# Block attention and MoE on one core: up products by seven block products, units of 768 tokens, down products interleaved with the next step's

## What was changed

The MoE loops are turned inside out: three units of 768 tokens, in each 16 steps (expert, pair of hidden groups), so 48 steps written out without loops. A step's up product is a 2 by 2 block product: depth halves of 256, two groups of 128 hidden columns, two halves of 384 tokens. It is computed by seven products of sums of blocks. GpSimd forms the weight sums and splits all seven in every step, so weights are loaded, summed and split again for each unit. Sums of x are made by GpSimd (the first unit's within attention, later ones in step 8 of the unit before); their hi and lo parts come from GpSimd in the first unit, and from ScalarE and VectorE in the last step of a unit for the next. ScalarE copies three partial sums out of PSUM, VectorE adds three quarters of h. A down tile takes both groups (6 matmuls), goes to one of two banks, and is multiplied by its gate and added to the total by VectorE in every step. ScalarE and GpSimd no longer write hi and lo of x for each pair of heads.

```diff
-    UNIT = 384
+    HT = 384
+    UNIT = 2 * HT
...
+    ALL = UNITS * STEPS
...
+        A11, A12, A22, S1, S2, S3, S4 = range(7)
+        B11, B21, T2, T3, T1, B22, T4 = range(7)
+        PRODUCT = {1: (A11, B11), 2: (A12, B21), 6: (S2, T2), 7: (S3, T3), 5: (S1, T1), 3: (S4, B22), 4: (A22, T4)}
...
+            def split_w1(s):
+                n = s % 2
+                raw = w1_raw[n]
+                pool.wait_ge(w1_loaded[n], 16 * (s // 2 + 1))
+                nc.gpsimd.tensor_tensor(raw[:, 4, :, :], raw[:, 0, :, :], raw[:, 3, :, :], ALU.add).then_inc(w1_summed, 1)
+                nc.gpsimd.tensor_tensor(raw[:, 6, :, :], raw[:, 1, :, :], raw[:, 0, :, :], ALU.subtract).then_inc(w1_summed, 1)
...
+                nc.gpsimd.tensor_tensor(raw[:, 5, :, :], raw[:, 4, :, :], raw[:, 1, :, :], ALU.subtract).then_inc(w1_summed, 1)
...
+                nc.gpsimd.tensor_tensor(raw[:, 7, :, :], raw[:, 2, :, :], raw[:, 5, :, :], ALU.subtract).then_inc(w1_summed, 1)
...
+                    pool.wait_ge(y_fill, 2 * (s - 1))
...
+                nc.gpsimd.tensor_scalar(w1_hi[n][:, :, :, :], raw[:, 1:8, :, :], 1.0, 1.0, ALU.mult, ALU.mult).then_inc(w1_split, 1)
+                pool.wait_ge(w1_split, s + 1)
+                nc.gpsimd.tensor_tensor(w1_lo[n][:, :, :, :], raw[:, 1:8, :, :], w1_hi[n][:, :, :, :].bitcast(F32),
+                                        ALU.subtract).then_inc(w1_ready, 1)
+
+            def split_w2(s):
...
+                    pool.wait_ge(down_done, TILES * (s - 1))
+                nc.gpsimd.tensor_scalar(w2_hi[n][:, :, :], w2_raw[n][:, :, :], 1.0, 1.0, ALU.mult, ALU.mult).then_inc(w2_split, 1)
+                pool.wait_ge(w2_split, s + 1)
+                nc.gpsimd.tensor_tensor(w2_lo[n][:, :, :], w2_raw[n][:, :, :], w2_hi[n][:, :, :].bitcast(F32),
+                                        ALU.subtract).then_inc(w2_ready, 1)
...
+            split_w1(0)
+            spread_inverse(PAIRS - 1, 1)
+            split_w2(0)
+            for s in range(1, ALL):
+                split_w1(s)
+                split_w2(s)
+                if s % STEPS == STEPS // 2 and s < ALL - STEPS:
+                    sum_blocks(s // STEPS + 1)        # four sums of 768 elements a partition
...
+            def keep(s, n):
+                act.wait_ge(x_fill, 4 * s + n + 1)
...
+                nc.scalar.copy((s1, u2, u4)[n][:, :], banks[:, X_UP[s % 2], 0:HT]).then_inc(kept, 1)
...
+            def add_quarter(s, q):
...
+                nc.vector.tensor_tensor(out[:, :], banks[:, bank, 0:HT], keeps[:, :], ALU.add).then_inc(c_done, 1)
...
+            for s in range(1, ALL):                    # VectorE
+                last = s % STEPS == STEPS - 1 and s + 1 < ALL
+                add_tile(s - 1, 0)
+                if last:
+                    next_lo(s, B11)
+                add_quarter(s, "11")
+                add_tile(s - 1, 1)
...
+            def product(s, p):
...
+                bank, done = (Z_UP, z_fill) if p == 2 else (Y_UP, y_fill) if p in (7, 4) else (X_UP[n], x_fill)
+                opens = p in (1, 2, 7)
+                for c in range(KC):                    # KC = 2
+                    for i, (x, y) in enumerate(((w1_hi, xc_lo), (w1_lo, xc_hi), (w1_hi, xc_hi))):
+                        last = nc.tensor.matmul(banks[:, bank, 0:HT], x[n][:, a, c, :], y[:, b, c, :],
+                                                start=opens and c == 0 and i == 0, stop=c == KC - 1 and i == 2,
+                                                skip_group_check=True)
+                last.then_inc(done, 1)
...
+            def down(s, i):
...
+                for g in range(2):
+                    for j, (x, y) in enumerate(((h_lo, w2_hi), (h_hi, w2_lo), (h_hi, w2_hi))):
+                        last = nc.tensor.matmul(banks[:, DOWN_BANK[n % 2], :], x[m][:, 2 * g + half, at:at + P], y[m][:, g, :],
+                                                start=g == 0 and j == 0, stop=g == 1 and j == 2)
+                last.then_inc(down_done, 1)
...
+            for s in range(1, ALL):                    # TensorE
+                product(s, 1)
+                down(s - 1, 0)
+                product(s, 2)
+                product(s, 6)
+                down(s - 1, 1)
+                product(s, 7)
+                product(s, 5)
+                down(s - 1, 2)
+                down(s - 1, 3)
+                product(s, 3)
+                down(s - 1, 4)
+                product(s, 4)
+                down(s - 1, 5)
+            for i in range(TILES):
+                down(ALL - 1, i)
```

More of the change, by code:

```diff
@@ L89, in place_buffer @@
             return end
-        GROUP_BYTES = 4 * 2 * BANK
-        lo_at = shared + GROUPS * GROUP_BYTES
         probs = [None] * CHUNKS
[L95 to L101, removed]
+        RAW_BYTES = 4 * 8 * 2 * P
+        top = w_at = shared + RAW_BYTES + 4 * 2 * BANK
+        zone = []
@@ L117, in block_attention_moe @@
-            assert top <= zone + GROUPS * GROUP_BYTES
-        top = lo_at + GROUPS * GROUP_BYTES
+        v_split_at = top
+        for r in range(2):
+            top = place_buffer("v_split", r, top)
+        probs_at = top
+        for c in range(CHUNKS):
+            shape = [P, 2, (c + 1) * P] if c < FULL else [P, 1, QW]
+            probs[c], top = place(f"probs{c}", shape, F32, top)
+        inv_wide, top = place("inv_wide", [P, FULL, 2, D], F32, top)
+        x_moved_at = top
+        x_moved, top = place("x_moved", [P, S], F32, top)
@@ L127, in block_attention_moe, with place_raw @@
[L127 to L130, removed]
+        w1_raw, w2_raw, w1_hi, w1_lo, w2_hi, w2_lo = ([None, None] for _ in range(6))
+        def place_raw(n, at):
+            w1_raw[n], at = place(f"w1_raw{n}", [P, 8, KC, P], F32, at)
+            w2_raw[n], at = place(f"w2_raw{n}", [P, 2, BANK], F32, at)
+            return at
@@ new lines, in block_attention_moe @@
+        assert top <= zone[1]
+        top = place_raw(1, zone[1])
+        s1, top = place("s1", [P, HT], F32, top)
+        u2, top = place("u2", [P, HT], F32, top)
+        c11, top = place("c11", [P, HT], F32, top)
+        assert top <= v_split_at
+        assert place_w2(0, v_split_at) <= probs_at
+        assert place_w1(1, probs_at) <= x_moved_at
+        top = place_w2(1, x_moved_at)
+        h_hi, h_lo = [None, None], [None, None]
+        for n in range(2):
+            h_hi[n], top = place(f"h_hi{n}", [P, 4, HT], F32R, max(top, pT_at))
+            h_lo[n], top = place(f"h_lo{n}", [P, 4, HT], F32R, top)
@@ L174, in block_attention_moe @@
         x_scaled = sem("x_scaled")
[L175 to L183, removed]
+        xt_ready = sem("xt_ready")
+        xc0_hi = sem("xc0_hi")
+        xc0_ready = sem("xc0_ready")
+        xc_hi_done = sem("xc_hi_done")
+        xc_ready = sem("xc_ready")
+        w1_loaded = [sem(f"w1_loaded{n}") for n in range(2)]
+        w2_loaded = [sem(f"w2_loaded{n}") for n in range(2)]
+        w1_summed = sem("w1_summed")
+        w1_split = sem("w1_split")
+        w1_ready = sem("w1_ready")
+        w2_split = sem("w2_split")
+        w2_ready = sem("w2_ready")
+        x_fill = sem("x_fill")
+        y_fill = sem("y_fill")
+        z_fill = sem("z_fill")
+        kept = sem("kept")
+        c_done = sem("c_done")
+        hi_done = sem("hi_done")
+        lo_done = sem("lo_done")
         down_done = sem("down_done")
         tile_added = sem("tile_added")
-        out_written = sem("out_written")
+        out_written = [sem(f"out_written{t}") for t in range(TILES)]
         EXPS = 2 * FULL + 1
@@ L276, in _, with store @@
                 load_next(2 * i + 1, 1)
[L277 to L292, removed]
+            load_w1(0)
+            load_w2(0)
+            sp.wait_ge(scores_ready, CHUNKS * PAIRS)
+            load_w1(1)
+            load_w2(1)
+            def store(u):
+                for i, t in enumerate(TILE_ORDER):
+                    sp.wait_ge(tile_added, TILES * (STEPS * (u + 1) - 1) + i + 1)
+                    sp.dma_start(out_d[:, u * TILES + t, :], total[:, t, :]).then_inc(out_written[t], 16)
+            for s in range(2, ALL):
+                sp.wait_ge(w1_ready, s - 1)
+                load_w1(s)
+                sp.wait_ge(w2_ready, s - 1)
+                load_w2(s)
+                if s % STEPS == 2 and s > STEPS:
+                    store(s // STEPS - 1)
+            store(UNITS - 1)
+            for done in out_written:
+                sp.wait_ge(done, 16 * UNITS)
         @block.gpsimd
@@ new lines, in first_blocks @@
+            def first_blocks(t):
+                if t == 4:
+                    pool.wait_ge(x_scaled, 2)
+                    first_hi(B11)
+                    first_lo(B11)
+                elif t == 6:
+                    pool.wait_ge(x_scaled, 4)
+                    first_hi(B21)
+                    first_lo(B21)
+                elif t == 8:
+                    pool.wait_ge(x_scaled, 6)
+                    sum_block(0, T1)
+                elif t == 9:
```

(298 more changed lines are left out.)

346 lines of the change are left out of this document (179 added, 167 removed).

## What the kernel has to compute

```python
def _attn_ref(q, k, v):                      # 4 batches, 8 heads, 576 positions, head size 64
    scores = scale * np.matmul(q, k.transpose(0, 1, 3, 2))
    mask = block_i >= block_j                # causal by blocks of 64
    scores = np.where(mask, scores, -1000000000.0)
    attn = softmax(scores)
    return np.matmul(attn, v)
...
def _moe_ref(x, domain_probs, w1, w2):       # x 2304 x 512, E = 4, w1 4 x 512 x 1024, w2 4 x 1024 x 512
    p = domain_probs / (domain_probs.sum(-1, keepdims=True) + 1e-09)
    for e in range(E):
        h = np.maximum(x @ w1[e], 0.0)
        out += p[:, e:e + 1] * (h @ w2[e])
```

## Baseline

| | |
|---|---|
| median of 3 runs | 1009.63 us (1008.25 to 1010.11) |
| the profiled execution's own time | 1009.3 us |
| its span in the profile | 1007.4 us |
| PE busy | 991.5 us, 98% |
| PE weight loads (PEld) busy | 897.0 us |
| DVE busy | 338.9 us, 34% |
| ACT busy | 267.9 us, 27% |
| POOL busy | 258.6 us, 26% |
| chain that ended last, by line | up matmuls (L730) 40%, down matmuls (L818) 39% |
| matmuls, L730 and L818 | 2304 and 1728 |
| GB/s in total | 37 |

### Its profile

The page is one execution under the profiler, slowest core; times in us unless marked ns, Lnnn a source line. Parts: engine busy times, 40 slices in busy tenths (PEclk is TensorE's granted clock), DMA queues, the critical chain, the costliest instruction groups (busy, mean ns, idle before and its releaser), DMA issues.

```text
span 1007.4 us, 15825 instructions
## 1 busy us (share of the span) xinstructions
PE 991.5 (98%) x5608; PEld 897.0 (89%) x5608; DVE 338.9 (34%) x629; ACT 267.9 (27%) x691; POOL 258.6 (26%) x245
## 2 busy tenths in 40 slices
PE   8999999899999999999999999999999999999998
PEld 7888888789999999999999999999999999999997
DVE  5999999742212221222122212221222112221221
ACT  6999989711111111111111111111111111111110
POOL 6788887680000008200000081000001810000000
PEclk9999999999999999999999999999999999999999
DMA  4322223130000003100000031000000200000000
GB/s 153 101 77 75 87 77 121 43 126 1 1 0 0 0 0 105 63 1 0 0 0 0 0 125 42 0 0 0 0 0 0 83 0 31 31 1 31 31 31 32
DMA packets 14274, 36.98 MB, mean 37 GB/s; under 512 B 1712, under 2 KB 1712, under 8 KB 14256
## 3 DMA queue, kind: packets, MB, share of 16 engines
q1 hardware_dynamic: 14256, 36.74, 11.0%
HBM read 32.02 MB, written 4.72 MB: 36 GB/s over the span
## 4 chain that ended last, share of the span: by engine, by line
PE 85%; ACT 7%; DVE 4%; issue 3%; POOL 1%; DVEq 0%; ACTq 0%; POOLq 0%
PE banks L730 40%; PE banks L818 39%; ACT probs L420 3%; PE banks L692 2%; PE banks L674 2%; DVE x_sum L534 1%; PE banks L711 1%; DVE neg_max L507 1%; ACT x_moved L432 1%; ACT pT_hi L426 1%; ACT x_hi L437 1%; PE banks L785 1%; DVE pT_lo L524 1%; PE banks L723 1%; DVE x_sum L543 0%
## 5 line engine op out<-in xcount | busy, mean ns | idle before, releaser
L818 PE MATMUL banks<-w_hi,h 128*128 128x512 f32 x1152 | 385.9, 389 | 1.4 <-DVE h L567 1.4
L567 DVE SCALAR_TENSOR_TENSOR h<-banks,h 128x384 fp32r<-128x384 f32 x192 | 106.9, 557 | 635.9 <-ACT h L449 635.9
L449 ACT ACTIVATE h<-banks 128x384 fp32r<-128x384 f32 x192 | 94.3, 491 | 697.3 <-PE banks L730 697.3
L730 PE MATMUL banks<-x_lo,w_hi 128*128 (+1 forms) x768 | 260.1, 339 | 1.5 <-POOL w_lo L376 1.5
L730 PE MATMUL banks<-x_hi,w_lo 128*128 (+1 forms) x768 | 259.8, 338 | 0.0
L730 PE MATMUL banks<-x_hi,w_hi 128*128 (+1 forms) x768 | 259.7, 338 | 0.0
L818 PEld LDWEIGHTS banks<-w_hi,h 128*128 128x128 f32 x1152 | 216.0, 188 | 39.3 <-DVE h L567 1.8
L818 PE MATMUL banks<-w_lo,h 128*128 128x512 f32 x576 | 224.1, 389 | 0.0
L373 POOL TENSOR_SCALAR w_hi<-w_raw 128x1024 fp32r<-128x1024 f32 x32 | 33.5, 1046 | 502.1 <-PE banks L818 500.6
L730 PEld LDWEIGHTS banks<-x_lo,w_hi 128*128 128x128 f32 x768 | 144.3, 188 | 9.2 <-POOL w_lo L376 1.7
L730 PEld LDWEIGHTS banks<-x_hi,w_lo 128*128 128x128 f32 x768 | 144.0, 187 | 7.3
(11 more groups left out here) (63 smaller groups left out, 637.1 us busy)
## 6 DMA issues: line engine op xcount, KB each, us to landing
w_raw<-w SPq DMA_DIRECT2D x32, 512.0 KB, 3.3
q_raw<-q SPq DMA_DIRECT2D x16, 320.0 KB, 3.0
v_raw<-v SPq DMA_DIRECT2D x16, 320.0 KB, 2.9
k_raw<-k SPq DMA_DIRECT2D x16, 288.0 KB, 3.2
out<-total SPq DMA_DIRECT2D x18, 256.0 KB, 2.1
gate_raw<-domain_probs SPq DMA_DIRECT2D x1, 36.0 KB, 5.9
```

Source lines behind the costliest of these rows:

```text
L449: nc.scalar.activation(h_hi[g % 2], banks[:, bank, 0:UNIT], ACT.Relu).then_inc(h_hi_ready, 1)
L567: nc.vector.scalar_tensor_tensor(h_lo[g % 2], banks[:, bank, 0:UNIT], 0.0, h_hi[g % 2].bitcast(F32), ALU.max, ALU.subtract).then_inc(h_lo_ ...
L730: last = nc.tensor.matmul(banks[:, bank, 0:UNIT], a[:, g, 0, c * P:(c + 1) * P], b[:, bass.ds(c * N + UNIT * u, UNIT)], start=c == 0 and i ...
L818: last = nc.tensor.matmul(banks[:, t, :], a[g % 2][:, rows], b[:, g, 1, :], start=g == 0 and i == 0, stop=g == GROUPS - 1 and i == 2)
```

## Forecast, written ahead of the run

TensorE was taken to bound the MoE steps. 1009.6 - 51 (fewer products) + 8 (sums of x) + 4 (unit changes) + 6 (seam) gave about 977 us, 979 with small waits; 8 in 10 between 967 and 998.

## On the chip

Change in run time: -1.1%.

The kernel with the change takes 998.36 us (997.24 to 999.14, 4 runs) against 1009.35 us for the kernel before on the same chips: a ratio of 0.9891 (95% interval 0.9874 to 0.9908), 11 us faster. The forecast was 979 us, between 967 and 998. The profiled execution's span is 997.4 us, 10.0 us under that of before.

What follows compares the result with a forecast made beforehand.

Steps and rivals of the forecast that it cites:

- a steady step takes 15.6 us and 48 steps save 51 us: MoE steps: TensorE's 42 up matmuls at 177 ns and 36 down at 227 make 15.6 us; 748 us for 799.
- GpSimd's 12.3 us, with waits 13, fit in a steady step: MoE steady step: GpSimd's weight sums and splits take 12.3 us, 13 with waits, of 15.6, so TensorE sets the pace.
- VectorE, put at 0.59 us an operation and 7.7 us a step: MoE step: VectorE's 13 operations at about 0.59 us take 7.7 us, results coming before TensorE needs them.
- the sums of x in step 8 make GpSimd 4 us late, 8 us in two: Step 8 of two units: four sums of 768, 1.8 us each, make GpSimd about 4 us late each time; 8 us.
- the seam costs about 6 us more: Between attention and MoE: 9 us of sums and splits and a last block of x cost about 6 us more.
- hi and lo of the next x cost 2 us at each unit change, 4 us: A unit's last step: hi and lo add some 6 us to VectorE; 2 us lost each, 4 us.
- The strongest way to slower, GpSimd above 16.9 us a step: MoE steps: GpSimd, slowed beside busier VectorE, sets the pace; about 1030 us at 17.2 us a step; slower overall 0.05.

## Afterwards

### Why the prediction was wrong

The kernel gained 11 us (998.36 against 1009.35) and not the 31 forecast. The main cause of the outcome: the seven-for-eight product saves its 51 us, and about 40 us of that go back, most of them as four waits of TensorE for GpSimd (30.6 us in all), which now sums and splits weights in every step, and as the lower clock behind them. With only the order of GpSimd's work altered, in the two steps with sums of x and twice at the seam between attention and MoE, the kernel took 974.33 us, 24 us less.

- **That a steady step takes 15.6 us and 48 steps save 51 us was right.** The same tiles come 15.58 us apart, and 48 steps are 748 us, since the matmuls kept their 177 and 227 ns.
- **That GpSimd's 12.3 us, with waits 13, fit in a steady step was right.** From 400 to 446.74 us, three steps, it was busy for 37.0 us, 12.3 a step, and it waited about 3.1 us a step for the down tiles of the step before (135.0 us in 44 waits). VectorE, put at 0.59 us an operation and 7.7 us a step, was too cheap: it was busy for 9.6 us a step (its h_lo from SBUF took 1155 ns and not 557), but in a steady step that cost nothing.
- **That the sums of x in step 8 make GpSimd 4 us late, 8 us in two, failed in size.** With the sums spread over four steps the kernel took 982.81 us, so they cost 15.6 us. The lateness is 5.7 and 5.4 us; the first comes from GpSimd's 21.3 us after the end of the step before (four sums 7.6 us for 7.2 forecast, w1's four sums 3.2 us for 2.8, w2's and w1's hi and lo 9.5 us for 9.4, and 1.0 us between them) less 15.6. So the lateness was forecast about 1.5 us too small each time, and there was no term for what follows a wait.
- **That term, put at nothing, is the clock.** After each of these two waits the granted clock was 0.50, the lower of its two levels, and the next blocks took 2.7 and 2.1 us more. With TensorE kept busy by transposes in the two waits, and GpSimd just as late, the kernel took 993.75 us: 4.6 us were the clock's. The Trainium skill says in "TensorE: Matmul & The Clock Gate", section "What's actually happening", that the throttled clock is the default and that activity releases it. The trace agrees, 0.50 after the idle stretches and 1.00 once blocks follow each other. The trace of the kernel before showed it too: 0.91 on average from 180 to 200 us, with its own short wait inside.
- **That the seam costs about 6 us more was the worst miss; it cost about 18, of which 2.7 are the clock's.** One wait was forecast, for w1 of step 0, whose sums and splits end at 201.0 us instead of 194.4. That one came, at about the size forecast. That attention itself takes as long as before was right too: its last block of transposes ahead of the wait starts at 190.93 us, before at 190.44. A second of 10.2 us was not seen: GpSimd works in order, and w2 of step 0, which has to wait until attention's last output has been added at 214.4 us, stood ahead of w1 of step 1. Doing step 0's w1 in GpSimd's idle time before gave 992.01 us (6.4 us less), and step 1's w1 ahead of step 0's w2 gave 994.74 us (3.6 us less).
- **That hi and lo of the next x cost 2 us at each unit change, 4 us, was low.** Those seven subtractions took 12.4 us a change (24.8 us in 14) and not the 6 forecast. With 16 of the 768 elements left in each, the kernel took 991.68 us, 6.7 us less, and the seven still took 8.2 us a change: most of that was waiting beside GpSimd. No run took GpSimd's work away from beside them, so it is not shown how much of the 6.7 us the meetings cost and how much the subtractions themselves. The Trainium skill states such meetings in "SBUF — State Buffer", section "Who interferes with whom": a VectorE instruction with two SBUF inputs contends with a GpSimd instruction that reads SBUF, and the order of issue decides which of them blocks. The trace agrees: a subtraction begun at 469.00 us beside GpSimd's w_lo (until 471.86) ended at 472.68, and one of 16 elements took 2.97 us where another took 0.16, and ended 0.03 us after the GpSimd subtraction that had begun before it.
- **The strongest way to slower, GpSimd above 16.9 us a step, did not come about.** GpSimd's subtraction of 1024 elements grew only from 2395 to 2576 ns beside the busier VectorE; what grew most was VectorE's time. The figures of that branch of the forecast were off as well: 48 steps of 17.2 us are 826 us, 27 more than the 799 of before, which gives 1036 us before any loss at the seam and not 1030; and a GpSimd of 16.65 us a step (799 divided by 48), not 16.9, would have eaten the whole gain.

Still open: of the 40 us that go back, 24 came back with the order of GpSimd's work and about 7 belong to the unit changes. The other 9 us or so lie for the most part at the seam of the kernel with the altered order. Its two waits of 4 us and one of 1.5 us there are again for GpSimd, but no run took them away.

### What to carry to other kernels

When a change moves work to an engine that was idle, a sum of its work per step is not enough: write its queue in order through the start, the end and every step with extra work, with what each item has to wait for, since one early item behind a late release holds up all behind it. Extra work for such an engine goes in pieces no larger than its slack in a step (here 3 us; one sum of 1.8 us in each of four steps left no wait in the trace, four in one step cost 15.6 us in two places). To a wait of TensorE, here of 5.4 to 10.2 us, add what the clock loses afterwards, here 2.1 to 2.7 us.

### What the runs showed of the hardware

Idle time of TensorE cost more than itself: after a wait of 5.7 us its first 6 matmuls took 2.29 us and not 1.06, and 44 transposes of no use in each of two such waits made the whole kernel 4.6 us faster. VectorE's time for the same subtraction of 384 elements depended on where its source lay and on GpSimd: 543 ns on average from PSUM, 1155 on average from SBUF, most of the time beside GpSimd, and 0.55 us from SBUF with GpSimd at rest. One of 768 elements took 3.68 us beside GpSimd, and the next one 0.94 us with GpSimd at rest.
